# Attention and two MLP layers in fp32: the first head filled by engines, V sums read earlier in two queues, and the first two MLP tiles split earlier

## The chip, the core and the metric

The kernel runs on one core of one Trainium2 chip. A core has five engines with a queue of instructions each: TensorE (PE in the profile; its weight loads are PEld), VectorE (DVE), ScalarE (ACT), GpSimd (POOL) and SyncE (SP, which here only issues DMAs). Each engine takes its instructions in the order in which they are written, and the order between engines is kept by semaphores. The metric is the device time of one run in microseconds (us). The kernel before takes 796.54 us, the median of three runs (796.53 to 796.62).

## The reference

```python
q_bits = (einsum('bhsd,dk->bhsk', q, proj) > 0)      # k_bits likewise, 6 bits
mask = q_bucket[:, :, :, None] == k_bucket[:, :, None, :]
scores = where(mask, matmul(q, k.T) / sqrt(D), -1e9)
attn = exp(scores - max(scores)); attn /= (sum(attn) + 1e-9)
x = matmul(attn, v)            # B 2, H 8, S 768, D 64 -> 1536 tokens x 512
h = x @ w_in1                  # 512 -> 2048
x = (h * tanh(softplus(h))) @ w_out1       # 2048 -> 512
h = x @ w_in2
P = a0 + a1*h + a2*h**2 + a3*h**3;  Q = 1 + |b0|*|h| + |b1|*h**2
out = (P / (Q + 1e-6)) @ w_out2
```

## The kernel before

All products are made in split precision: a value is written as a rounded high part and a low part (`_hi`, `_lo`), and a product takes two or three matmuls of the parts. So every value that a matmul reads costs one instruction for the high part (mostly on ScalarE) and one for the low part (VectorE or GpSimd).

**Attention.** The 16 heads go in pairs (i, s) with s 0 or 1. `q` and `k` of a pair are loaded transposed (`q_raw`, `k_raw`, 128 rows = two heads of 64) and split into `q_hi, q_lo, k_hi, k_lo`. Twelve matmuls with the signs' projection (`bit_sums`, L424) and a comparison (`bucket_bits`, L806) give the bucket bits `code`, GpSimd scales them (`scale_code`, L964). The scores of a head take two matmuls per half row block with the operand pairs `qb`/`kb` and `qa`/`ka`. These four tensors hold high and low parts one above the other, 64 rows each, and the bits below: six copies of 64 rows (`spread_part`, L329) and two of 12 rows (`spread_code`, L340) put them there, all as DMAs on SyncE's queue. TensorE waits for all eight (`spread[s]`) before a head's first scores.

A head has six row tiles t. For each, VectorE copies the masked scores out with their maximum (`row_max`, L814), ScalarE takes the exponential (`exp`, L615), TensorE transposes (L463), ScalarE and VectorE split the transposed tile (`high_probs` L633, `low_probs` L825; GpSimd does tile 3 from `y_f`), and TensorE multiplies with V (`probs_v`, L483) into the one bank `ps_o`, once per half of the rows. The bank holds the sums of high and low V in two halves of the partitions: ScalarE copies one of them out (`out_part`, L642), VectorE adds the other (`out_sum`, L834, giving `x_f`), and only then may the next `probs_v` start to write the bank (`xf_ok`). In the order written by hand, `row_max` and `exp` run two tiles ahead and `scores` three. GpSimd splits the next pair's q and k (`split_qk`, L953 to L960) in the first head of each pair, and waits with it until the spread copies of the pair at hand have landed. The first and last pairs are written out, the others are a loop.

**MLP.** Three chunks of 512 tokens, 16 tiles f of 128 hidden columns, twice (two layers). Tile f: 12 matmuls (`hidden`, L548 to L550) into a bank, the activation over ScalarE, VectorE and GpSimd, the split of g into `g_hi` (ScalarE, `high_hidden`, L733) and `g_lo` (GpSimd, `low_hidden`, L1057), and 12 matmuls four tiles later (`output`, L575 to L577 in layer 0). TensorE makes tiles 0 and 1 inside the last head (`EARLY`), tiles 2 to 4 after it, and then `output(0)`, tile 5, `output(1)`, tile 6, and so on. In ScalarE's and GpSimd's order the split of tile f - 1 stands at the end of step f. GpSimd's step f is `first_front` (two multiplies, L1037 and L1040), the split of tile f - 1, and from f = 2 on a weight split (L1075).

## Time and profile before

| what | value |
| --- | --- |
| median of three runs | 796.54 us |
| profiled execution, its own time | 793.63 us |
| its span, first to last instruction | 791.8 us |
| TensorE busy | 764.4 us, 97% |
| VectorE, ScalarE, GpSimd busy | 85%, 74%, 73% |
| mean granted TensorE clock | 0.993 |
| share of TensorE in the chain that ended last | 91% |

The span is what the trace covers; the profiled execution's own time is 1.8 us longer. A busy TensorE counts each matmul with its run through the array, so the next one starts before the last one's end. The 40 slices of the page show where TensorE falls below 9 tenths and where its clock does:

```profile
PE   4899999999999899999999999999999999999998
PEclk8999999999999999999999999999999999999999
```

### The profile page before, as it was taken

What the parts mean: (1) busy time and instruction counts of PE and PEld (TensorE: products, weight loads), DVE (VectorE), ACT (ScalarE), POOL (GpSimd) and SP (SyncE); (2) the same over time, 40 slices, a digit from 0 to 9 for tenths busy, and PEclk for the clock granted to TensorE, in tenths of its full rate; (3) what the DMA queues carried; (4) which work ended last, traced back from release to release, by engine and by line L of the source; (5) the groups of instructions that cost most, each with busy time, mean ns of one, the idle gap of its engine ahead of it and who ended that gap; (6) DMA issues with size and microseconds to landing.
All of it is one profiled execution on the core that took longest, in us unless ns stands there. A gap on an engine that the chain in (4) does not pass through costs nothing.

```text
span 791.8 us, 12539 instructions
## 1 busy us (share of the span) xinstructions
PE 764.4 (97%) x3792; PEld 650.8 (82%) x3792; DVE 674.2 (85%) x747; ACT 585.2 (74%) x1073; POOL 579.1 (73%) x475
## 2 busy tenths in 40 slices
PE   4899999999999899999999999999999999999998
PEld 3799999999988788888888888888888888888886
DVE  3788888888886899988888789979999898859984
ACT  2688889888896677757655667779888787668774
POOL 2557676686653799978876699978987687747864
PEclk8999999999999999999999999999999999999999
DMA  7647547557340033100000012221200100010001
GB/s 201 152 99 185 153 105 180 141 119 183 83 118 1 16 91 107 53 1 2 1 0 1 1 46 61 62 74 36 71 26 1 54 1 0 1 42 13 1 1 53
DMA packets 35757, 50.19 MB, mean 63 GB/s; under 512 B 3840, under 2 KB 20480, under 8 KB 35712
## 3 DMA queue, kind: packets, MB, share of 16 engines
q1 hardware_dynamic: 35712, 49.63, 24.2%
q8 instruction: 23, 0.38, 0.2%
q14 instruction: 22, 0.18, 0.1%
HBM read 26.42 MB, written 3.15 MB: 37 GB/s over the span
## 4 chain that ended last, share of the span: by engine, by line
PE 91%; issue 2%; DVE 2%; ACT 1%; SPq 1%; DMA 1%; POOL 1%; DVEq 0%; ACTq 0%; POOLq 0%
PE bank L549 11%; PE bank L550 11%; PE bank L548 11%; PE ps_o L483 9%; PE ps_t L463 6%; PE ps_s L448 6%; PE bank L575 6%; PE bank L576 6%; PE bank L577 6%; PE bank L583 6%; PE bank L585 6%; PE bank L584 6%; PE ps_r L424 2%; DVE x_f L834 1%; SPq L329 1%
## 5 line engine op out<-in xcount | busy, mean ns | idle before, releaser
L1057 POOL TENSOR_TENSOR g_lo<-t_g,g_hi 128x512 fp32r<-128x512 f32 x96 | 125.2, 1304 | 68.6 <-ACT g_hi L733 68.6
L904 DVE RECIPROCAL bank<-t_d 128x512 f32<-128x512 f32 x48 | 160.9, 3351 | 15.7 <-ACT t_d L707 15.6
L915 DVE RECIPROCAL bank<-t_e 128x512 f32<-128x512 f32 x48 | 160.8, 3350 | 1.5 <-POOL t_e L1049 1.5
L814 DVE TENSOR_SCALAR_CACHE_REDUCE prob<-ps_s 128x768 f32<-128x768 f32 x96 | 91.6, 955 | 22.9 <-PE ps_s L448 20.3
L615 ACT ACTIVATE prob<-prob,nmax 128x768 f32<-128x768 f32 x96 | 90.3, 941 | 11.8 <-DVE prob L814 11.8
L550 PE MATMUL bank<-x_hi,w_b 128*128 128x512 f32 x240 | 94.7, 395 | 0.0
L549 PE MATMUL bank<-x_lo,w_b 128*128 128x512 f32 x240 | 94.7, 395 | 0.0
L548 PE MATMUL bank<-x_hi,w_b 128*128 128x512 f32 x240 | 94.7, 395 | 0.0
L825 DVE TENSOR_TENSOR pt_lo<-ps_t,pt_hi 128x384 fp32r<-128x384 f32 x160 | 81.4, 550 | 12.4 <-ACT pt_hi L633 11.6
L633 ACT ACTIVATE pt_hi<-ps_t 128x384 fp32r<-128x384 f32 x160 | 69.8, 490 | 29.2 <-PE ps_t L463 29.0
L463 PE MATMUL ps_t<-tab,prob 128*128 128x128 f32 x576 | 79.2, 273 | 0.8 <-DVE pt_lo L825 0.8
L707 ACT ACTIVATE t_d<-t_u,cst 128x512 f32<-128x512 f32 x48 | 34.8, 724 | 60.4 <-POOL t_u L1037 38.8
L733 ACT ACTIVATE g_hi<-t_g 128x512 fp32r<-128x512 f32 x96 | 59.9, 624 | 24.7 <-DVE t_g L918 24.7
L1037 POOL TENSOR_TENSOR t_u<-t_u,t_e 128x512 f32<-128x512 f32 x48 | 63.0, 1313 | 17.9 <-ACT t_u L696 17.3
L448 PE MATMUL ps_s<-kb,qb 128*128 128x384 f32 x192 | 68.7, 358 | 5.1 <-DMA ka<-code 5.1
L1049 POOL TENSOR_TENSOR t_e<-t_d,t_e 128x512 f32<-128x512 f32 x48 | 63.3, 1319 | 13.8 <-ACT t_d L721 13.8
L463 PEld LDWEIGHTS ps_t<-tab,prob 128*128 128x128 f32 x576 | 68.1, 140 | 5.2 <-issue 1.7
L1040 POOL TENSOR_TENSOR t_g<-t_g,t_u 128x512 f32<-128x512 f32 x48 | 66.5, 1386 | 6.9
L448 PE MATMUL ps_s<-ka,qa 128*128 128x384 f32 x192 | 65.7, 342 | 0.0
L1052 POOL TENSOR_TENSOR t_g<-t_g,t_u 128x512 f32<-128x512 f32 x48 | 62.2, 1295 | 0.0
L912 DVE TENSOR_TENSOR t_g<-bank,t_g 128x512 f32<-128x512 f32 x48 | 32.9, 685 | 28.5 <-ACT t_u L726 28.5
L548 PE MATMUL bank<-x_hi,w_a 128*128 128x512 f32 x144 | 56.3, 391 | 0.0
(123 smaller groups left out, 2077.2 us busy)
## 6 DMA issues: line engine op xcount, KB each, us to landing
w_raw<-moe_w_in_dram SPq DMA_DIRECT2D x32, 256.0 KB, 2.7
w_raw<-moe_w_out_dram SPq DMA_DIRECT2D x32, 256.0 KB, 2.8
q_raw<-q_dram SPq DMA_DIRECT2D x8, 384.0 KB, 4.2
k_raw<-k_dram SPq DMA_DIRECT2D x8, 384.0 KB, 4.6
qb<-q_hi SPq DMA_DIRECT2D x16, 192.0 KB
qa<-q_hi SPq DMA_DIRECT2D x16, 192.0 KB
qb<-q_lo SPq DMA_DIRECT2D x16, 192.0 KB
kb<-k_hi SPq DMA_DIRECT2D x16, 192.0 KB
```

The lines of the kernel that those rows point to most:

```text
L448: z = mm(ps_s[:, t % 2, o, 0:HALF], x[:, s, t * P:(t + 1) * P], y[:, s, half_cols[o]], start=m == 0, stop=m == 1)
L463: z = tr(ps_t[:, o, kt * P:(kt + 1) * P], prob[:, t % 3, (o * OT + kt) * P:(o * OT + kt + 1) * P], ident)
L483: z = mm(ps_o[:, 0:HALF], va[:, s, kt, :], y[:, c, kt, :, :].rearrange("p t q -> p (t q)"), start=j == 0, stop=j == 2 * QT - 1)
L548: mm(z, whi, hi, start=k == 0, stop=False)
L549: mm(z, whi, lo, start=False, stop=False)
L550: x = mm(z, wlo, hi, start=False, stop=k == KT - 1)
L615: fn(prob[:, t % 3, :], prob[:, t % 3, :], ACT.Exp, bias=nmax[:, j:j + 1], scale=-1.0, accum_out=rsum[:, t, s:s + 1]).then_inc(ex_ok, 1)
L814: nc.vector.tensor_scalar(prob[:, t % 3, :].rearrange("p (o k) -> p o k", o=2), ps_s[:, t % 2, :, 0:HALF], MASKED, FAR, ALU.min, ALU.min, ...
L825: tt(of_tile(pt_lo, t, o), by_key(ps_t[:, o, 0:HALF]), of_tile(pt_hi, t, o).bitcast(F32), ALU.subtract).then_inc(ptl_ok, 1)
L904: nc.vector.reciprocal(inverse[:, :], t_d[:]).then_inc(rc_ok, 1)
L915: nc.vector.reciprocal(inverse[:, :], t_e[:, j, :]).then_inc(rc_ok, 1)
L1057: tt(g_lo[:, f % 4, :], t_g[:, f % 2, :], g_hi[:, f % 4, :].bitcast(F32), ALU.subtract).then_inc(gl_ok, 1)
```

## The change

It has three parts. (1) The first head's `qa, qb, ka, kb` are no longer filled by DMAs: ScalarE makes two of the 64-row copies and both 12-row copies into `qa`, VectorE makes one 64-row copy, GpSimd three and the 12-row copies into `ka`, each multiplied by -BIG on the way. TensorE waits for these ten instructions in place of the eight DMAs. SyncE issues V's first load right behind the table, then the second head's six spread copies, the second pair's q and k, and the second head's bits. VectorE fills a tile with ones first of all, and TensorE runs 16 matmuls of 384 columns on it before the bit sums and 8 behind them; nothing reads what they write. (2) In all later heads `out_part` stands ahead of `exp` in ScalarE's order, and `out_sum` ahead of `row_max` in VectorE's. (3) At MLP tiles 1 and 2 of the first chunk, the split of the tile before stands in the middle of the step: on ScalarE ahead of `t_d`, on GpSimd between its two multiplies.

```diff
+PARTS_ACT, PARTS_DVE, PARTS_POOL = 4, 1, 5
+WARM = (16, 8)
+        def hurried(layer, c, f):
+            return layer == 0 and opening(c) and f in (1, 2)
 SP:
             sp.dma_start(tab[:], table).then_inc(tab_ld, 16)
+            load_v(0)
+            sp.sem_inc(spread[0], DIST)
             for n in range(2):
                 sp.wait_ge(qk_hi, n + 1)
                 for part in ((0, 1), (3, 4))[n]:
-                    spread_part(0, part)
+                    spread_part(1, part)
                 sp.wait_ge(qk_lo, n + 1)
-                spread_part(0, (2, 5)[n])
-            load_v(0)
+                spread_part(1, (2, 5)[n])
+            load_qk(1)
             sp.wait_ge(code_ok, 1)
-            spread_code(0)
-            load_qk(1)
-            spread_head(0, 1)
             spread_code(1)
 PE:
-                if t == 0:
+                if first(i, s) and t == 0:
+                    pe.wait_ge(part_act, PARTS_ACT)
+                    pe.wait_ge(part_dve, PARTS_DVE)
+                    pe.wait_ge(part_pool, PARTS_POOL)
+                elif t == 0:
                     pe.wait_ge(spread[s], DIST * i + DIST)
+            def warm_up(count):
+                for m in range(count):
+                    mm(ps_o[:, 0:HALF], ones[:, 0:P], ones[:, P:P + HALF], start=True, stop=True)
             def prologue():
+                pe.wait_ge(warm_ok, 1)
+                warm_up(WARM[0])
                 pe.wait_ge(c_dve, SETUP)
                 for n in range(2):
                     for half, bank in enumerate((ps_r, ps_t[:, 0, :])):
                         bit_sums(0, half, n, bank)
+                warm_up(WARM[1])
 ACT:
+                act.wait_ge(qk_hi, 2)
+                fn(ka[0:D, 0, :], k_hi[0:D, :].bitcast(F32), ACT.Copy).then_inc(part_act, 1)
+                fn(qb[0:D, 0, :], q_hi[0:D, :].bitcast(F32), ACT.Copy).then_inc(part_act, 1)
+                act.wait_ge(z_ok, 2)
+                for half in range(2):
+                    act.wait_ge(r_ok, half + 1)
+                    fn(qa[D:D + ROWS, 0, half_cols[half]], code[0:ROWS, half_cols[half]].bitcast(F32),
+                       ACT.Copy).then_inc(part_act, 1)
...
                     high_probs(i, s, t)
+                    if t == 2 and not first(i, s):
+                        out_part(*before(i, s), 1)
+                    if t == 5:
+                        out_part(i, s, 0)
                     ahead(exp, i, s, t + 2)
...
                 chunk_before(0, c, f)
+                if hurried(0, c, f):
+                    high_hidden(0, c, f - 1)
                 act.wait_ge(u_ok, n + 1)
 DVE:
+                nc.vector.memset(ones, 1.0).then_inc(warm_ok, 1)
+                dve.wait_ge(qk_lo, 2)
+                nc.vector.tensor_scalar(kb[0:D, 0, :], k_lo[0:D, :].bitcast(F32), 1.0, None,
+                                        ALU.mult).then_inc(part_dve, 1)
...
+                    if t in (0, 3) and not first(i, s):
+                        out_sum(*before(i, s), t // 3)
                     ahead(row_max, i, s, t + 2)
 POOL:
+                for n, (dst, src, sent, value) in enumerate(((qa[0:D, 0, :], q_hi, qk_hi, 1), (qb[D:P, 0, :], q_lo, qk_lo, 1),
+                                                             (kb[D:P, 0, :], k_hi, qk_hi, 2))):
+                    pool.wait_ge(sent, value)
+                    if n:
+                        pool.wait_ge(part_pool, n)
+                    ts(dst, src[0:D, :].bitcast(F32), 1.0, 1.0, ALU.mult, ALU.mult).then_inc(part_pool, 1)
                 pool.wait_ge(z_ok, 2)
+                for half in range(2):
+                    pool.wait_ge(r_ok, half + 1)
+                    pool.wait_ge(part_pool, 3 + half)
+                    ts(ka[D:D + ROWS, 0, half_cols[half]], code[32:32 + ROWS, half_cols[half]].bitcast(F32), -BIG, 1.0,
+                       ALU.mult, ALU.mult).then_inc(part_pool, 1)
...
                 tt(t_u[:, j, :], t_u[:, j, :], t_e[:, j, :], ALU.mult).then_inc(u_ok, 1)
+                if hurried(0, c, f):
+                    low_hidden(0, c, f - 1)
                 pool.wait_ge(h_cp, n + 1)
```

The order of GpSimd's queue at the start, before (the cleared parts of `qa` and `ka`, the bits, V, then the next pair's q):

```order
L1002 MEMSET qa 64x1536
L1003 MEMSET ka 64x1536
L964 ISA
L964 TENSOR_SCALAR code<-code,tab 128x768
L973 TENSOR_SCALAR va<-v_raw 128x6x64
L975 TENSOR_TENSOR va<-v_raw,va 128x6x64
L953 TENSOR_SCALAR q_hi<-q_raw 128x768
```

and after:

```order
L1035 MEMSET qa 64x1536
L1036 MEMSET ka 64x1536
L1042 ISA
L1042 TENSOR_SCALAR qa<-q_hi 64x768
L1042 TENSOR_SCALAR qb<-q_lo 64x768
L1042 TENSOR_SCALAR kb<-k_hi 64x768
L1047 TENSOR_SCALAR ka<-code 12x384 x2
L997 TENSOR_SCALAR code<-code,tab 128x768
L1006 TENSOR_SCALAR va<-v_raw 128x6x64
```

Five copies stand ahead of the scaling of the bits, which the second head's bits and everything behind it on GpSimd follow.

VectorE's queue in the first pair, second head, at its tile 3 (`prob,nmax` is `row_max`, `x_f` is `out_sum`), before:

```order
L825 TENSOR_TENSOR pt_lo<-ps_t,pt_hi 128x3x128 x2
L814 TENSOR_SCALAR prob,nmax<-ps_s 128x768
L834 TENSOR_TENSOR x_f<-ps_o,o_part 64x384
L814 TENSOR_SCALAR prob,nmax<-ps_s 128x768
L825 TENSOR_TENSOR pt_lo<-ps_t,pt_hi 128x3x128 x2
L820 RECIPROCAL rinv<-rinv 128x12
```

and after:

```order
L854 TENSOR_TENSOR pt_lo<-ps_t,pt_hi 128x3x128 x2
L863 TENSOR_TENSOR x_f<-ps_o,o_part 64x384
L843 TENSOR_SCALAR prob,nmax<-ps_s 128x768 x2
L854 TENSOR_TENSOR pt_lo<-ps_t,pt_hi 128x3x128 x2
L849 RECIPROCAL rinv<-rinv 128x12
```

The sum has moved ahead of one `row_max`; the same holds at tile 0 of every head but the first.

GpSimd's queue over the first MLP tiles, before (`t_u`, `t_g` are the two multiplies of a tile, `x_lo` the last attention outputs):

```order
L1037 TENSOR_TENSOR t_u<-t_u,t_e 128x512
L1040 TENSOR_TENSOR t_g<-t_g,t_u 128x512
L997 TENSOR_TENSOR x_lo<-y_f,x_hi 128x384 x2
L1057 TENSOR_TENSOR g_lo<-t_g,g_hi 128x512
L1037 TENSOR_TENSOR t_u<-t_u,t_e 128x512
L1040 TENSOR_TENSOR t_g<-t_g,t_u 128x512
L1057 TENSOR_TENSOR g_lo<-t_g,g_hi 128x512
L1075 TENSOR_TENSOR w_b<-w_raw,w_b 128x512
```

and after:

```order
L1084 TENSOR_TENSOR t_u<-t_u,t_e 128x512
L1106 TENSOR_TENSOR g_lo<-t_g,g_hi 128x512
L1089 TENSOR_TENSOR t_g<-t_g,t_u 128x512
L1030 TENSOR_TENSOR x_lo<-y_f,x_hi 128x384 x2
L1084 TENSOR_TENSOR t_u<-t_u,t_e 128x512
L1106 TENSOR_TENSOR g_lo<-t_g,g_hi 128x512
L1089 TENSOR_TENSOR t_g<-t_g,t_u 128x512
L1124 TENSOR_TENSOR w_b<-w_raw,w_b 128x512
```

The first `g_lo` has moved ahead of one multiply and two `x_lo`, the second ahead of one multiply.

## Rows read from the trace of the kernel before

**Rows 1.** The waits of TensorE over the whole span: who, whom, us in total, times, longest.
```profile
PE ps_s L448 <- DMA ka<-code: 5.1, 1, 5.1
...
PE ps_o L483 <- DVE x_f L834: 4.7, 14, 0.4
...
PE ps_r L424 <- POOL q_lo L956: 3.3, 1, 3.3
...
PE bank L575 <- issue: 2.3, 1, 2.3
...
PE ps_o L483 <- ACT y_f L633: 1.2, 2, 1.0
```

**Rows 2.** The timeline of the start: start us, us, engine, line, operation, count, idle before.
```profile
5.46 0.96 DVE L856 SCALAR_TENSOR_TENSOR q_lo<-q_raw,q_hi 128x768 fp32r<-128x768 f32 x1 [1.29 <-ACT q_hi L654]
...
9.82 0.62 DVE L806 TENSOR_SCALAR code<-ps_r,tab 128x384 fp32r<-128x384 f32 x1 [2.32 <-PE ps_r L424]
...
13.03 0.76 SPq L340 DMA_DIRECT2D ka<-code  x1
...
15.34 0.69 PE L448 MATMUL ps_s<-kb,qb 128*128 128x384 f32 x1 [5.10 <-DMA ka<-code]
...
17.02 0.96 DVE L814 TENSOR_SCALAR_CACHE_REDUCE prob<-ps_s 128x768 f32<-128x768 f32 x1 [6.06 <-PE ps_s L448]
...
21.08 0.85 SPq L340 DMA_DIRECT2D ka<-code  x1
...
24.58 0.83 POOL L953 TENSOR_SCALAR q_hi<-q_raw 128x768 fp32r<-128x768 f32 x1 [8.71 <-DMA ka<-code]
...
28.14 0.44 PE L424 MATMUL ps_r<-q_hi,pjm 128*128 128x384 f32 x1 [3.27 <-POOL q_lo L956]
```

**Rows 3.** The table of stretches: busy time, clock (PEclk), DMA share, at start and MLP start.
```profile
11.00:15.34 4.34, 0.00 (x1) 0.01 (x1) 0.00 (x0) 0.00 (x0) 1.88 (x3) 0.72 0.74 180
...
15.34:20.15 4.81, 4.81 (x17) 4.43 (x18) 2.35 (x5) 1.87 (x3) 0.53 (x1) 0.55 0.97 287
...
266.40:272.20 5.80, 3.52 (x9) 2.70 (x9) 4.63 (x4) 3.57 (x7) 5.66 (x6) 0.71 0.00 0
```

**Rows 4.** The chain of waits, a scores group in it: start us, us, what.
```profile
29.59 0.70 PE ps_s L448 x4
```

**Rows 5.** The timeline of one pair, around the V sum of a head's end.
```profile
134.96 0.95 PE L483 MATMUL ps_o<-pt_lo,va 128*128 128x384 f32 x4
...
136.76 0.48 ACT L642 ACTIVATE o_part<-ps_o 64x384 f32<-64x384 f32 x1
...
137.78 0.56 DVE L834 TENSOR_TENSOR x_f<-ps_o,o_part 64x384 f32<-64x384 f32 x1
...
138.40 0.98 PE L483 MATMUL ps_o<-pt_hi,va 128*128 128x384 f32 x4 [0.43 <-DVE x_f L834]
```

**Rows 6.** The timeline, GpSimd's multiply without and beside a VectorE instruction.
```profile
270.04 1.29 POOL L1040 TENSOR_TENSOR t_g<-t_g,t_u 128x512 f32<-128x512 f32 x1
...
280.68 1.56 POOL L1040 TENSOR_TENSOR t_g<-t_g,t_u 128x512 f32<-128x512 f32 x1
```

**Rows 7.** The table of stretches, 20 us of the loop over pairs.
```profile
130.00:150.00 20.00, 19.35 (x129) 18.20 (x128) 16.99 (x35) 17.54 (x41) 16.90 (x15) 1.00 0.58 127
```

**Rows 8.** The timeline of the first MLP tiles.
```profile
265.15 0.61 ACT L733 ACTIVATE g_hi<-t_g 128x512 fp32r<-128x512 f32 x1
...
267.39 1.28 POOL L1057 TENSOR_TENSOR g_lo<-t_g,g_hi 128x512 fp32r<-128x512 f32 x1
...
268.77 0.65 PE L575 MATMUL bank<-g_hi,w_a 128*128 128x512 f32 x1 [2.27 <-issue]
...
276.74 1.30 POOL L1057 TENSOR_TENSOR g_lo<-t_g,g_hi 128x512 fp32r<-128x512 f32 x1
```

**Rows 9.** The chain of waits, matmuls behind the stall and at full clock.
```profile
269.42 0.43 PE bank L576
...
272.66 0.23 PE bank L575
```

More of the change, by code:

```diff
@@ L97, in build @@
         pj = y_f[:, KT - 1, 0:2 * P].rearrange("p (n m) -> p n m", n=2)
+        ones = y_f[:, 0, 0:(P + HALF) // 2].bitcast(BF16)
         ab = sb("ab", [P, 8], F32)
@@ L164, in build @@
         code_ok, z_ok = sem("code_ok"), sem("z_ok")
+        part_act, part_dve, part_pool = sem("part_act"), sem("part_dve"), sem("part_pool")
+        warm_ok = sem("warm_ok")
         vh_ok, v_ok = sem("vh_ok"), sem("v_ok")
@@ L667, in head @@
                         first_front(0, 0)
-                    if t == 2 and not first(i, s):
-                        out_part(*before(i, s), 1)
-                    if t == 5:
-                        out_part(i, s, 0)
                     if (s, t) in ((0, 3), (1, 4)) and not opening(i):
@@ L783, in step @@
                     out_high(PAIRS - 1, 1)
-                if b := back(layer, c, f, 1):
+                if not hurried(layer, c, f) and (b := back(layer, c, f, 1)):
                     high_hidden(*b)
@@ L868, in head @@
                         bucket_bits(i + 1, s)
-                    if t in (0, 3) and not first(i, s):
-                        out_sum(*before(i, s), t // 3)
                     if t == s + 1 and not opening(i):
@@ L1003, in prologue @@
                 nc.gpsimd.memset(ka[D:P, :, :].bitcast(F32), 0.0).then_inc(z_ok, 1)
-                pool.wait_ge(z_ok, 2)
+                for n, (dst, src, sent, value) in enumerate(((qa[0:D, 0, :], q_hi, qk_hi, 1), (qb[D:P, 0, :], q_lo, qk_lo, 1),
[4 more added lines that the diff above has]
+                    ts(dst, src[0:D, :].bitcast(F32), 1.0, 1.0, ALU.mult, ALU.mult).then_inc(part_pool, 1)
+                pool.wait_ge(z_ok, 2)
+                for half in range(2):
[3 more added lines that the diff above has]
+                       ALU.mult, ALU.mult).then_inc(part_pool, 1)
+                pool.wait_ge(part_act, PARTS_ACT)
+                pool.wait_ge(part_dve, PARTS_DVE)
+                pool.wait_ge(part_pool, PARTS_POOL)
                 scale_code(0)
@@ L1064, in step @@
                     out_low(PAIRS - 1, 1)
-                if layer == 0 and (b := back(layer, c, f, 1)):
+                if layer == 0 and not hurried(layer, c, f) and (b := back(layer, c, f, 1)):
                     low_hidden(*b)
```

## The prediction

> **What bounds the kernel now.** I read the busy shares first: TensorE is busy 97% of the span and is 91% of the chain that ended last, so only what makes TensorE wait, or run at a lower clock, can be won; shorter work of another engine wins nothing by itself. Then TensorE's own waits [rows 1]: one of 5.1 us for the DMAs that fill the first head's operands, one of 3.3 us for `q_lo` of the second pair, one of 2.3 us (shown as issue) ahead of the first `output`, and sixteen short ones, 4.7 + 1.2 us, ahead of `probs_v`. The timeline of the start [rows 2] shows the first two at their places, the clock of three stretches [rows 3] shows that TensorE ran at a mean of 0.55 of full speed behind the first wait and at 0.71 around the third. These stretches mix the two levels, 1.2 and 2.4 GHz. The three parts of the change aim at three different sets of these waits, so I price them apart.
>
> **Part 1, the start.** The pitch of a 384-column matmul at 2.4 GHz is 0.70 / 4 = 0.175 us [rows 4]; at 1.2 GHz twice that. `q_lo` is made at 5.46 for 0.96 us [rows 2] and `k_lo` right behind it, to 7.5; nothing of this is removed. The twelve bit matmuls before end in the comparison at 9.82 [rows 2]. With the clock up they are short enough that only k's matmuls stand behind `k_lo`: three of 0.175 from 7.6, and some 0.3 through the array, so the first comparison could be at 8.45 and the second could end at 9.6. Then the copies of 12 rows and 384 columns, two in a row on ScalarE and two on GpSimd. No row shows one; a copy of 64x384 by ScalarE takes 0.48 [rows 5] and a comparison of 384 columns 0.62 [rows 2], and below nothing they can't be, as the last one follows the last comparison. I take 0.5, the nearest row. The last ends at 10.2 and the first scores would start at 10.35. The 64-row copies cost ScalarE two and GpSimd three of about 0.83 (GpSimd's 128x768 copy [rows 2]) and end near 8.2, beside the bit sums.
>
> Against this stands GpSimd beside VectorE. A GpSimd multiply takes 1.29 us alone and 1.56 beside a two-input VectorE subtract, 0.27 more [rows 6]. Here `q_lo`, `k_lo` and a copy meet three GpSimd copies, where GpSimd was idle before. I put 0.27 on two of these meetings, 0.55 us, on the chain to the bits: scores at 10.9 instead of 15.34, a gain of 4.45. The Trainium skill (SBUF — State Buffer, Who interferes with whom) goes further: a VectorE instruction with two SBUF inputs and a GpSimd instruction that reads SBUF exclude each other for the whole instruction, whichever comes second. The first form of that costs what the rows show; the second would hold `k_lo` and VectorE's copy for up to two GpSimd copies of 0.83, and is the third rival.
>
> The first `row_max` follows the scores' start by 1.68 us [rows 2]; at full clock 0.70 + 0.25 = 0.95 would do, and a little more is won on the next tile: 0.85 in all. That asks for the sixteen idle matmuls: at 0.35 each they last 5.6 us from about 1.1, if the clock does not rise under them, and end near 6.7, at the time of `q_lo`; so they cost nothing, unless the clock stays down, and then 0.2.
>
> Now the wait for the second pair's `q_lo`. TensorE was there at 28.14 - 3.27 = 24.87 [rows 2] and is there at 24.87 - 4.45 - 0.85 = 19.57. GpSimd's split starts when the second head's bits have landed. Its own copies end near 10.8, scaling takes 0.9, and SyncE issues the second copy of the bits at about 12.9. From that issue to GpSimd's start it took 3.5 us (21.08 to 24.58) with two loads and six copies ahead of it in the queue, and 2.3 us (13.03 to 15.34) with less [rows 2]. In the new order the same two loads and six copies stand ahead, but most issued long before; I take 3.0, start 15.9, and 3.56 us of split as before (24.58 to 28.14): 19.45. The wait is gone by a hair. TensorE passes this place at 19.6 instead of 28.14, a gain of **8.5 us**. Best case (no meeting cost, DMA 2.3): 9.1. Worst case (GpSimd's copies in full, clock down, DMA 3.5): 6.5. What is late next is VectorE, which does `row_max` and `pt_lo` of each tile in turn from its first one on, with small waits of TensorE that exist already. V's load is issued some 7 us earlier, far ahead of its first reader.
>
> **Part 2, V sums first.** The sixteen waits ahead of `probs_v` sum to 5.9 us [rows 1]. Each is longer than its row says, as a group of four matmuls is shown with 0.98 us [rows 5] where the chain charges 0.70 [rows 4]; measured by the pitch the typical one is 0.16 longer, 16 x 0.16 = 2.6, so 8.5 us is the most. At the place shown [rows 5] V's matmuls end at 135.91, but ScalarE first does an exponential and copies at 136.76; VectorE first does a `row_max` and adds at 137.78 to 138.34, and TensorE starts at 138.40. In the new order the copy runs from 135.95 to 136.45, the sum from 136.6 (VectorE's `pt_lo` ends then) to 137.2, and TensorE, free at 137.8, does not wait: 0.6 won. The price is that `exp` and `row_max` come about 0.45 later. Both run two tiles ahead, so TensorE does not ask for them at once, but `pt_lo` and `pt_hi` stand behind them, and TensorE's next but one transpose waits for those. VectorE and ScalarE have 2.5 to 3 us free in 20, TensorE 0.65 [rows 7]. In even heads' tile 0 and in the last head I see room; at tile 3 of odd heads, seven places of about 0.37, ScalarE also has a weight split and the sums' guard, `pt_hi` comes later, and I expect most of the gain to turn into a wait for `pt_lo` at the next transposes. 8.5 less 7 x 0.36 leaves **6.0 us**. Ends: 8.5 if nothing comes late, 1 if the late `pt_lo` eats nearly all. A new idle wait on VectorE for `o_part` is possible at every place, and behind it in its queue are `row_max` and `pt_lo`.
>
> **Part 3, the first MLP tiles.** TensorE is ready for `output(0)` at 268.77 - 2.27 = 266.5; `g_lo` of tile 0 is made at 267.39 to 268.67 [rows 8]. With `g_hi` directly behind ScalarE's copy of tile 1 (about 263.2) instead of at 265.15, `g_lo` stands behind one GpSimd multiply, 264.1 to 265.4. The stall of 2.27 goes, with 1.1 to spare. Behind it the clock was down: nine matmuls of 512 columns at 0.43 instead of 0.23 [rows 9], 1.8 us, in the stretch with a mean clock of 0.71 [rows 3]. Without a stall I expect it to stay up, as it does through the shorter waits of the loop (1.00 [rows 7]). That is 4.1. What is late next: TensorE does 48 matmuls to `output(2)` and is there at 266.5 + 48 x 0.23 = 277.6; `g_lo` of tile 2 ends at 278.04 [rows 8], not earlier than before, since GpSimd does the same work up to it, perhaps 0.2 later. A new stall of some 0.7 with the semaphores. Later tiles gain on GpSimd again. I take **3.3 us**; ends 2.2 (the clock falls all the same) and 4.1.
>
> **The sum.** 8.5 + 6.0 + 3.3 = 17.8. The profiled execution took 793.63 us, 1.8 more than its span; less 17.8 it is 775.8. The three timed runs' median is 796.54, 2.9 above the profiled one, with no part of the kernel to put that on, so I carry the difference over: 796.54 - 17.8 = 778.7 us.
>
> **The rivals.** First: the V sums' waits move instead of going. VectorE's 0.45 of delay meets TensorE at `pt_lo`, part 2 gives 1 instead of 6: 783.7. For it speaks that three engines are near full in the loop [rows 7], against it the 2.5 us free. Second: the idle matmuls do not bring the clock up, or it falls again in the pause before the scores, as it did in the pause of the 5.1 us wait (0.72 to 0.55 [rows 3]): the bits come 1.4 later and the scores run at half speed, 0.85 and a little more: 781.6. Third: GpSimd's copies hold VectorE in full, the scores start at 11.9: about 1 us more, 779.7. Fourth: the second head's bits land late because SyncE's queue and the DMA engines are busy with more at once, and a wait of 1 to 3 us for `q_lo` stays: 780.7. Fifth, on the other side: VectorE and ScalarE now stop in order at `o_part` in every head. If TensorE's V matmuls are late for them, VectorE idles, `pt_lo` slips, TensorE is later still and so is the next V sum. There are 31 such places; the other parts give 11.8, so it decides from 0.38 us per place on, and at 0.6 (a `row_max` in part) it costs 18.6: 803. At the shown place the copy is ready 0.15 ahead of VectorE, so it should not.
>
> **How the numbers follow.** Forecast 0.5 (own range 776 to 781), first rival 0.2, second 0.1, third 0.08, fourth 0.07, fifth 0.05. The range 773 to 786 reaches from the best ends of parts 1 and 2 to past the first rival, and leaves out the fifth and mixtures of several misses. Within 0.2% (1.6 us, about what a measurement of this kernel can tell from no change) or slower comes only from the fifth: faster 0.95, same 0.02, slower 0.03.
>
> **What would show it.** Right: the first scores near 10.9 with a pitch of 0.175, the wait for `q_lo` under 0.5, VectorE's `q_lo` or `k_lo` a little longer than 0.96; no wait for `x_f` in even heads' tile 0, a few for `pt_lo`; no clock below 1 after the start; a wait of 0.3 to 1 us ahead of the third `output`, none ahead of the first. Wrong: waits for `x_f` as many as before, scores at half clock, or a clock dip where the MLP starts.

## The result, and the profile after

| what | before | after |
| --- | --- | --- |
| median of the timed runs | 796.53 us (4 runs, 794.47 to 796.62) | 776.67 us (4 runs, 776.43 to 778.28) |
| ratio, with its 95% interval | | 0.9771 [0.9755, 0.9788] |
| profiled execution, its span | 793.63 us, 791.8 us | 776.82 us, 775.0 us |
| mean granted TensorE clock | 0.993 | 1.000 |

The changed kernel is 2.3% faster; 778.7 us was forecast. On another chip the two medians were 795.27 and 777.39 us (9 and 5 runs, ratio 0.978 [0.9765, 0.9795]): 17.9 us between them, against 19.9 on the first chip and 16.8 between the two profiled executions.

The slices of the page of after, TensorE busy and its granted clock:

```profile
PE   8999999999999999999999999999999999999998
PEclk9999999999999999999999999999999999999999
```

The 8 in slice 14, the start of the MLP, is a 9 now, and the first slice of the clock has gone from 8 to 9. The first slice of TensorE has gone from 4 to 8, but much of that is idle matmuls. The clock's first digit says nothing of the first microseconds: the 16 idle matmuls stand 0.32 us apart (5.30 us in all, below), which is the lower level, and yet the row counts them as full. The level ahead of the first change on record is not in it. The same goes for the mean of 1.000.

The waits of TensorE in after (who, whom, us in total, times, longest), which answer to [rows 1]:

```profile
PE ps_o L503 <- DVE y_f L872: 1.5, 1, 1.5
PE ps_t L475 <- DVE pt_lo L854: 0.9, 3, 0.4
...
PE bank L594 <- POOL g_lo L1106: 0.2, 1, 0.2
```

The 5.1 us for the DMA, the 4.7 for `x_f` in 14 places, the 3.3 for `q_lo` and the 2.3 of issue are gone. The 1.5 us at the top is the start of the idle matmuls, which wait for VectorE's ones. `pt_lo` is not new, it was 0.8 us in three places before. What is new is small: one `g_lo`, 0.4 for a `row_max` of the first head, 0.3 for the `ka` of the first scores, and 0.2 each for the second head's bits and for `q_lo`.

The timeline of the start in after (start us, us, engine, line, operation, count, idle before), which answers to [rows 2]:

```profile
1.46 5.30 PE L503 MATMUL ps_o<-y_f 128*128 128x384 bf16 x16 [1.46 <-DVE y_f L872]
...
5.46 0.83 POOL L1042 TENSOR_SCALAR qa<-q_hi 64x768 fp32r<-64x768 f32 x1 [1.96 <-ACT q_hi L673]
5.48 1.61 DVE L886 SCALAR_TENSOR_TENSOR q_lo<-q_raw,q_hi 128x768 fp32r<-128x768 f32 x1 [1.30 <-ACT q_hi L673]
...
7.01 0.95 DVE L886 SCALAR_TENSOR_TENSOR k_lo<-k_raw,k_hi 128x768 fp32r<-128x768 f32 x1
...
7.17 1.48 POOL L1042 TENSOR_SCALAR qb<-q_lo 64x768 fp32r<-64x768 f32 x1 [0.89 <-DVE q_lo L886]
...
9.26 0.62 DVE L835 TENSOR_SCALAR code<-ps_r,tab 128x384 fp32r<-128x384 f32 x1 [0.19 <-PE ps_r L432]
...
11.33 0.41 PE L460 MATMUL ps_s<-kb,qb 128*128 128x384 f32 x1 [0.35 <-POOL ka L1047]
...
13.33 0.76 SPq L349 DMA_DIRECT2D ka<-code  x1
...
16.36 0.83 POOL L986 TENSOR_SCALAR q_hi<-q_raw 128x768 fp32r<-128x768 f32 x1 [2.43 <-DMA ka<-code]
...
19.98 0.44 PE L432 MATMUL ps_r<-q_hi,pjm 128*128 128x384 f32 x1 [0.18 <-POOL q_lo L989]
```

The scores start at 11.33 instead of 15.34, and the second pair's bit sums at 19.98 instead of 28.14. The first `code` is only 0.56 earlier, 9.26 against 9.82, where 8.45 was possible: `q_lo`, which began within 0.02 us of before, took 1.61 us instead of 0.96, beside a copy of GpSimd that began 0.02 earlier, and GpSimd's next copy took 1.48 instead of 0.83 beside `k_lo`. How much of the way from the forecast 10.9 to 11.33 this explains stands further below.

The table of stretches of after: 20 us of the loop, which answers to [rows 7], and the start of the MLP, which answers to the third row of [rows 3]:

```profile
130.00:150.00 20.00, 20.00 (x134) 19.39 (x134) 18.12 (x39) 17.30 (x40) 13.82 (x13) 1.00 0.49 125
250.00:266.00 16.00, 15.77 (x69) 12.53 (x68) 13.16 (x8) 11.59 (x21) 15.86 (x14) 1.00 0.12 34
```

In the loop the table shows no idle time of TensorE at all any more; rests that are shorter than a matmul's run through the array do not show in it, and the experiments will find some. Where the MLP starts, the clock stays at 1.00 (0.71 before). GpSimd is busy for 15.86 of 16 us there, so it is what the next wait comes from.

To say how much each part brought, the distance between three fixed points of TensorE's stream is compared, all from the timeline:

| point | before | after | moved by | forecast |
| --- | --- | --- | --- | --- |
| bit sums of the second pair | 28.14 | 19.98 | 8.16 | 8.5 (part 1) |
| first matmul of the MLP | 246.65 | 233.52 | 13.13, so 4.97 more | 6.0 (part 2) |
| first matmul of `output(2)` | 281.53 | 264.70 | 16.83, so 3.70 more | 3.3 (part 3) |

Behind `output(2)` nothing moves: the spans differ by 16.8. The forecast sum was 17.8.

### The profile page after: what moved, and what is told of

The parts are those of the page before. It is cut to its first block, busy times and chain, and to the rows that moved or that the text cites. A ratio compares the mean times of both kernels' runs of the same rounds, so it can differ in the third digit from the quotient of the medians.

```text
span 775.0 us, 12598 instructions
## 1 busy us (share of the span) xinstructions
PE 766.8 (99%) x3816; PEld 649.0 (84%) x3816; DVE 673.9 (87%) x749; ACT 590.0 (76%) x1077; POOL 583.9 (75%) x480
## 4 chain that ended last, share of the span: by engine, by line
PE 65%; POOL 2%; issue 0%; ACT 0%; POOLq 0%
PE bank L568 11%; PE bank L569 11%; PE bank L567 11%; PE bank L602 6%; PE bank L604 6%; PE bank L603 6%; PE bank L594 6%; PE bank L595 5%; PE bank L596 5%; POOL t_g L1089 1%; POOL t_u L1084 0%; POOL x_lo L1030 0%; POOL g_lo L1106 0%; POOL w_b L1124 0%; ACT t_u L723 0%
## 5 line engine op out<-in xcount | busy, mean ns | idle before, releaser
L652 ACT ACTIVATE pt_hi<-ps_t 128x384 fp32r<-128x384 f32 x160 | 70.7, 490 | 20.0 <-PE ps_t L475 19.9
L475 PE MATMUL ps_t<-tab,prob 128*128 128x128 f32 x576 | 83.3, 278 | 1.7 <-DVE pt_lo L854 0.9
L475 PEld LDWEIGHTS ps_t<-tab,prob 128*128 128x128 f32 x576 | 65.8, 140 | 14.0 <-DVE pt_lo L854 6.3
```

Source lines behind the costliest of these rows:

```text
L475: z = tr(ps_t[:, o, kt * P:(kt + 1) * P], prob[:, t % 3, (o * OT + kt) * P:(o * OT + kt + 1) * P], ident)
```

## The experiments

Each run is timed against before on its own chip. The chips and runs differ by a microsecond or so, so the spans of the profiled executions and the fixed points are what is compared; after's span is 775.0 (774.5 in its repetition at the end), so half a microsecond between two spans is no more than one and the same kernel shows. From the MLP's first matmul to the end of the span nine of the twelve profiled executions with part 3 take 541.5 us (within 0.1).

**Part 1 undone.** The reverse of the diff's part 1, in core:

```diff
-                for n, (dst, src, sent, value) in enumerate(((qa[0:D, 0, :], q_hi, qk_hi, 1), ...
-            def warm_up(count):
-                    spread_part(1, part)
+                    spread_part(0, part)
+            spread_code(0)
+            load_qk(1)
+            spread_head(0, 1)
```

> Part 1 undone (first head filled by DMAs, no idle matmuls), parts 2 and 3 kept. Theory A, the three parts add up: the span rises from 775.0 by the 8.2 us that the second pair's bit sums came earlier (28.14 to 19.98), to 783.2, and the wait for the DMA (5.1) and the wait for q_lo (3.3) are back. Rival B, part of the 8.2 would have been given back later without part 1 (the waits in the loop depend on when pair 0 ends): span under 781.

Measured: 787.33 us, ratio 0.9906 [0.9889, 0.9922], span 784.9. That is 1.7 us above theory A and the opposite of rival B. So part 1 is worth 9.9 us beside the two others, more than the 8.16 that the first table shows. The timeline of TensorE in this run, at the second pair's bit sums, and a row of its table of stretches:

```profile
28.56 0.44 PE L428 MATMUL ps_r<-q_hi,pjm 128*128 128x384 f32 x1 [3.04 <-POOL q_lo L962]
...
29.20 1.32 PE L467 MATMUL ps_t<-tab,prob 128*128 128x128 f32 x6
```

```profile
29.36:32.77 3.41, 3.41 (x14) 3.41 (x13) 0.94 (x2) 1.90 (x4) 3.29 (x3) 0.50 0.11 25
```

TensorE waited 3.04 us for `q_lo` as in before, and 0.8 us after it had started again its clock fell to the lower of its two levels, 1.2 GHz (granted clock 0.50): scores of 0.52 instead of 0.34 each, 0.32 apart instead of 0.175, six transposes in 1.32 instead of 0.82, up to 32.77. In before, the same wait of 3.27 us [rows 2] was followed by none of this. From these bit sums to the next ones this run took 8.93 us, before 7.45. So what before's profile shows as a wait of 3.3 us costs 3.3 or about 1.5 more, by whether the clock falls, and part 1 takes away the risk with the wait. 0.4 us of the 9.9 is there at these bit sums already (28.56 against 28.14 of before); half of that is `q_lo`, which began 0.21 later behind its load.

**Part 2 undone**: both engines' order as before.

```diff
 ACT:
                     high_probs(i, s, t)
-                    if t == 2 and not first(i, s):
-                        out_part(*before(i, s), 1)
-                    if t == 5:
-                        out_part(i, s, 0)
                     ahead(exp, i, s, t + 2)
...
+                    if t == 2 and not first(i, s):
+                        out_part(*before(i, s), 1)
+                    if t == 5:
+                        out_part(i, s, 0)
 DVE:
-                    if t in (0, 3) and not first(i, s):
-                        out_sum(*before(i, s), t // 3)
                     ahead(row_max, i, s, t + 2)
...
+                    if t in (0, 3) and not first(i, s):
+                        out_sum(*before(i, s), t // 3)
```

> Part 2 undone (out_part behind exp, out_sum behind row_max), parts 1 and 3 kept. Theory A: between the second pair's bit sums and the first MLP matmul the kernel after is 5.0 us shorter than before, so the span rises to 780.0 and the waits for x_f ahead of probs_v (14 to 16 of them) are back. Rival B: the shorter start had removed some of these waits anyway, and the swap is worth under 3.5: span below 778.5.

Measured: 783.01 us, ratio 0.9854 [0.9838, 0.987], span 779.9. Theory A: the waits for `x_f` are back, 4.6 us in 14 places. Part 2 is worth 4.9 (5.4 against after's repetition), and a pair of the loop takes 28.42 us in after and 28.90 here. One head's second half, in TensorE's timeline of this run and then of after:

```profile
121.59 0.87 PE L475 MATMUL ps_t<-tab,prob 128*128 128x128 f32 x6
123.39 0.97 PE L495 MATMUL ps_o<-pt_hi,va 128*128 128x384 f32 x4 [0.22 <-DVE x_f L863]
124.20 0.82 PE L475 MATMUL ps_t<-tab,prob 128*128 128x128 f32 x6
...
126.25 0.82 PE L475 MATMUL ps_t<-tab,prob 128*128 128x128 f32 x6
...
128.29 0.82 PE L475 MATMUL ps_t<-tab,prob 128*128 128x128 f32 x6
130.24 0.98 PE L495 MATMUL ps_o<-pt_hi,va 128*128 128x384 f32 x4 [0.43 <-DVE x_f L863]
131.38 0.38 PE L475 MATMUL ps_t<-tab,prob 128*128 128x128 f32 x2
```

```profile
119.89 0.87 PE L475 MATMUL ps_t<-tab,prob 128*128 128x128 f32 x6
...
122.00 0.82 PE L475 MATMUL ps_t<-tab,prob 128*128 128x128 f32 x6
...
124.35 1.01 PE L475 MATMUL ps_t<-tab,prob 128*128 128x128 f32 x6
...
126.60 0.84 PE L475 MATMUL ps_t<-tab,prob 128*128 128x128 f32 x6
...
129.08 1.01 PE L475 MATMUL ps_t<-tab,prob 128*128 128x128 f32 x6
```

Read the starts. Old order: 121.59 to 124.20 is 2.61, after 2.11: 0.50 won at the first sum. 128.29 to 131.38 is 3.09, after 126.60 to 129.08 is 2.48: 0.61 won at the second. Between them 124.20 to 128.29 is 4.09, and after 4.60: 0.51 given back, in two steps of 0.30 and 0.21, and no idle time is printed for either of them. A group of six transposes that takes 1.01 instead of 0.82 has such a rest inside. So of the 1.11 won at these two sums 0.51 turns into rests of TensorE right between them, ahead of transposes that need the later `pt_lo`.

The pairs do not bring it evenly. From the second pair's bit sums (19.81 here) to the first MLP matmul (238.36) this run takes 5.01 us longer than after. The five equal pairs of the loop (48.86 to 193.24 here, 48.33 to 190.44 in after) hold 2.27 of that; from there to the MLP, mainly the last pair, it is 2.04 (45.12 here, 43.08 in after). The last pair has no next one to prepare; that this is why it gains more is argued, not tested.

**One half of part 2 at a time.** ScalarE's copy early and VectorE's sum where it was, and then the reverse:

```diff
 DVE (first run):
-                    if t in (0, 3) and not first(i, s):
-                        out_sum(*before(i, s), t // 3)
                     ahead(row_max, i, s, t + 2)
...
+                    if t in (0, 3) and not first(i, s):
+                        out_sum(*before(i, s), t // 3)
 ACT (second run):
                     high_probs(i, s, t)
-                    if t == 2 and not first(i, s):
-                        out_part(*before(i, s), 1)
-                    if t == 5:
-                        out_part(i, s, 0)
                     ahead(exp, i, s, t + 2)
...
+                    if t == 2 and not first(i, s):
+                        out_part(*before(i, s), 1)
+                    if t == 5:
+                        out_part(i, s, 0)
```

> The kernel after, with VectorE's part of the new order undone: the sum of the V products stands behind the row maximum again, while ScalarE's copy of the other half stays ahead of its exponential. Part 2 as a whole is worth 4.9 us (783.0 without it, 776.7 to 777 with it). Theory A (VectorE's row maximum ends last before the sum, so the early copy alone frees nothing): 782 to 783, TensorE's waits for the sums back at about 4.6 us in 14, and perhaps 0.3 us lost because the exponentials are later. Theory B (ScalarE's copy was what the sum waited for, and the row maximum lay beside it): 778 to 779, waits for the sums under 1.5 us.

> The kernel after, with ScalarE's part of the new order undone: its copy of one half of the V products stands behind the exponential again, while VectorE's sum stands ahead of the row maximum, so VectorE stops for the copy. Theory A (the sum then starts right behind the copy, 0.4 us earlier than in the old order, TensorE's wait goes, VectorE has the idle time to spare): 778 to 780, VectorE's idle time ahead of the sum about 0.5 us in each of 31 places, few waits of TensorE for the sums, some more for the low parts. Theory B (VectorE idle at every place makes its row maxima and low parts late and TensorE loses more than it wins; the fifth rival of the prediction made real): 784 or more, TensorE waits for the low parts of the probabilities 4 us and more.

Measured: ScalarE alone 782.23 us, ratio 0.9854 [0.9839, 0.9869], span 779.7, `x_f` waits 5.2 us in 15 places. VectorE alone 792.22 us, ratio 0.9974 [0.9964, 0.9983], span 789.8. With both old it was 779.9, with both new 775.0. So ScalarE's half by itself brings 0.2, which is less than two runs of one kernel differ by, VectorE's half by itself costs 9.9, and the two together bring 4.9: the effects don't add. For the first run theory A held, for the second theory B. The waits of TensorE in the second run, and of VectorE:

```profile
PE ps_t L475 <- DVE pt_lo L854: 8.8, 25, 0.6
```

```profile
DVE x_f L863 <- ACT o_part L661: 22.1, 30, 0.8
```

The waits for `x_f` did go (0.9 us are left, in 2 places), as theory A said, and VectorE stands idle for `o_part` 30 times, 0.74 us each. What is behind it in its queue is late, and TensorE waits for `pt_lo` 25 times. One such place in the timeline of this run:

```profile
95.30 0.49 ACT L661 ACTIVATE o_part<-ps_o 64x384 f32<-64x384 f32 x1
...
95.91 0.55 DVE L863 TENSOR_TENSOR x_f<-ps_o,o_part 64x384 f32<-64x384 f32 x1 [0.60 <-ACT o_part L661]
...
96.38 0.94 DVE L843 TENSOR_SCALAR_CACHE_REDUCE prob<-ps_s 128x768 f32<-128x768 f32 x1
```

The row maximum that used to run while ScalarE copied now starts at 96.38, behind 0.60 of rest and 0.55 of sum. In after, the same copy stands ahead of the exponential, and `x_f` is not among the waits of VectorE that the view of after lists.

**Part 3 undone.**

```diff
-            return layer == 0 and opening(c) and f in (1, 2)
+            return layer == 0 and opening(c) and f < 0
```

> Part 3 undone (g of MLP tiles 0 and 1 split at the end of the next step), parts 1 and 2 kept. Theory A: from the first MLP matmul to output(2) the kernel after is 3.7 us shorter than before, so the span is 778.7, with a wait of 2.3 us ahead of the first output and matmuls of 512 columns at a pitch of 0.43 behind it. Rival B, the clock falls at another moment and stays up behind the same wait: 777.1.

Measured: 780.37 us, ratio 0.9822 [0.9805, 0.9838], span 777.8. Theory A by its mechanism, the span 0.9 below its 778.7. From the first MLP matmul to `output(2)` it took 34.72 us, in after 31.18: part 3 is worth 3.54. The span shows 2.8 of it, since this run comes to the first MLP matmul 0.7 us earlier (232.84 against 233.52), as after's repetition does (232.99), whose code is that of after. Its timeline and its table of stretches there:

```profile
254.96 0.76 PE L594 MATMUL bank<-g_hi,w_a 128*128 128x512 f32 x1 [2.28 <-issue]
255.52 0.63 PE L595 MATMUL bank<-g_lo,w_a 128*128 128x512 f32 x1
```

```profile
250.00:260.00 10.00, 7.72 (x28) 5.91 (x27) 7.76 (x4) 7.28 (x13) 9.71 (x10) 0.83 0.00 0
```

Both halves of the term are there: the stall of 2.28, then matmuls 0.43 apart instead of 0.23.

**The early split for one more tile.**

```diff
-            return layer == 0 and opening(c) and f in (1, 2)
+            return layer == 0 and opening(c) and f in (1, 2, 3)
```

> The kernel after, with the early split of the tile before at MLP tiles 1, 2 and 3 of the first chunk in place of 1 and 2. Theory A (the 0.42 us that TensorE loses ahead of the third group of output products is the low part of tile 2 standing behind one multiply of GpSimd): the wait ahead of the third group goes, the third group starts 0.4 us earlier, 776.3. Theory B (GpSimd is the bound of this stretch, so the wait moves to the next group, for the low part of tile 3, or the next tile's second multiply is late for ScalarE and VectorE): the same 776.7, with a wait of 0.3 to 0.6 us one or two groups later.

Measured: 777.56 us, ratio 0.9786 [0.9772, 0.9801], span 775.7. Theory B. Here `output(2)` starts 30.78 us behind the first MLP matmul (31.18 in after), without a wait. `output(3)` starts 36.82 behind it (36.85 in after), with this row in the timeline:

```profile
269.84 0.50 PE L594 MATMUL bank<-g_hi,w_a 128*128 128x512 f32 x1 [0.28 <-POOL g_lo L1106]
```

The wait was passed on by one group, and the 0.4 us with it. From the first MLP matmul to the end this run takes 1.2 us longer than after. 0.8 of it is one wait in the second layer for VectorE's `t_g`; the same wait came in the run with only sixteen idle matmuls (below), whose MLP is that of after, so it is not put down to this edit. What brings it is open.

**No idle matmuls, and only the first sixteen.**

```diff
-WARM = (16, 8)
+WARM = (0, 0)
...
-WARM = (16, 8)
+WARM = (16, 0)
```

> Change complete but without the 16 and 8 idle matmuls (the tile of ones is still written). Theory A, the clock is what they buy: the bit sums run at a pitch of 0.33 instead of 0.175, the codes come 1.0 to 1.7 later, the first scores start at 12.5 and run at half clock, span 777 to 778. Rival B, GpSimd's copies set the start of the scores and the first head is bound by VectorE anyway: the span rises by less than 0.7, to at most 775.7.

> The kernel after with the 8 idle matmuls between the bit sums and the first scores left out, the 16 ahead of the bit sums kept. Theory A (the bit sums alone keep the clock through a pause of 1.5 to 2 us, as in the run without any idle matmul, whose scores ran at full speed 1.9 us after bit sums at half speed): the scores run at a pitch of 0.175, 776.7. Theory B (the 8 are what carries the clock over the pause): scores at 0.32 to 0.35 each, 0.85 to 1.2 us later by row tile 2, 777.0 to 777.9.

Measured: without any, 777.82 us, ratio 0.9785 [0.9769, 0.9801], span 775.6; with the first sixteen 776.95 us, ratio 0.977 [0.9757, 0.9784], span 775.8. TensorE's timeline without any:

```profile
10.50 0.52 PE L432 MATMUL ps_t<-k_lo,pjm 128*128 128x384 f32 x1
10.82 0.52 PE L432 MATMUL ps_t<-k_hi,pjm 128*128 128x384 f32 x1
12.73 0.41 PE L460 MATMUL ps_s<-kb,qb 128*128 128x384 f32 x1 [1.39 <-POOL ka L1047]
12.98 0.34 PE L460 MATMUL ps_s<-ka,qa 128*128 128x384 f32 x1
13.15 0.34 PE L460 MATMUL ps_s<-kb,qb 128*128 128x384 f32 x1
```

The bit sums run at the lower level (0.32 apart), the scores behind a rest of 1.4 us at the higher one (0.175 apart). Theory A of the first run held for the bit sums and not for the scores' clock, and the span of 775.6 is the one that rival B named. So the sixteen do raise the clock for the bit sums, and bring the scores forward by 1.40 us; the eight are not what keeps it up. Of the 1.40, 1.06 is left at the second pair's bit sums (21.04 against 19.98) and 0.6 at the MLP (234.15 against 233.52; 1.2 against the repetition's 232.99). The second pair's wait for `q_lo` is not there in this run; what else makes up for it in the first pairs was not followed. In the run with sixteen the first scores came at 12.17, but its loads landed later and `k_lo` met a copy of GpSimd, so its start says nothing of the eight. Their pitch was 0.175 behind a rest of 1.70 us, as theory A of that run had it, and the MLP starts at 233.33, no later than in after: the eight could be left out.

**GpSimd held back at the start**: both of its copies wait for `q_lo`, ScalarE makes the third.

```diff
-PARTS_ACT, PARTS_DVE, PARTS_POOL = 4, 1, 5
+PARTS_ACT, PARTS_DVE, PARTS_POOL = 5, 1, 4
...
+                fn(kb[D:P, 0, :], k_hi[0:D, :].bitcast(F32), ACT.Copy).then_inc(part_act, 1)
...
-                for n, (dst, src, sent, value) in enumerate(((qa[0:D, 0, :], q_hi, qk_hi, 1), (qb[D:P, 0, :], q_lo, qk_lo, 1),
-                                                             (kb[D:P, 0, :], k_hi, qk_hi, 2))):
+                for n, (dst, src, sent, value) in enumerate(((qa[0:D, 0, :], q_hi, qk_lo, 1), (qb[D:P, 0, :], q_lo, qk_lo, 1))):
```

> The kernel after, with GpSimd's copies at the start held back: its two 64-row copies both wait for VectorE's low part of q, and the third one is ScalarE's now. Theory A (an instruction of GpSimd that reads the on-chip memory and one of VectorE with two inputs from it hold each other up in full, so VectorE's low part of q took 1.61 us beside GpSimd's copy, where it takes 0.96 alone): VectorE's low part of q takes 0.96 again, the comparisons come 0.5 to 0.65 earlier, the first scores at 10.7 to 10.9 instead of 11.33, 776.1 to 776.4. Theory B (the 1.61 is something else, as the landing of q's load): it stays at 1.5 to 1.6 and the scores at 11.3 or later, since ScalarE has a copy more: 776.7 to 777.2.

Measured: 777.07 us, ratio 0.9789 [0.9767, 0.9811], span 775.0. Its timeline:

```profile
5.80 0.96 DVE L887 SCALAR_TENSOR_TENSOR q_lo<-q_raw,q_hi 128x768 fp32r<-128x768 f32 x1 [1.61 <-ACT q_hi L673]
...
6.79 0.96 DVE L887 SCALAR_TENSOR_TENSOR k_lo<-k_raw,k_hi 128x768 fp32r<-128x768 f32 x1
6.85 1.60 POOL L1042 TENSOR_SCALAR qa<-q_hi 64x768 fp32r<-64x768 f32 x1 [3.34 <-DVE q_lo L887]
...
8.82 0.62 DVE L836 TENSOR_SCALAR code<-ps_r,tab 128x384 fp32r<-128x384 f32 x1
...
11.04 0.41 PE L460 MATMUL ps_s<-kb,qb 128*128 128x384 f32 x1 [0.49 <-POOL ka L1047]
...
16.80 0.84 POOL L987 TENSOR_SCALAR q_hi<-q_raw 128x768 fp32r<-128x768 f32 x1 [3.17 <-DMA ka<-code]
...
20.41 0.44 PE L432 MATMUL ps_r<-q_hi,pjm 128*128 128x384 f32 x1 [0.92 <-POOL q_lo L990]
```

Theory A held for the start: `q_lo` takes 0.96 again. From its start it is 3.02 us to the first `code` instead of 3.78 (0.76 less) and 5.24 to the first scores instead of 5.85; the load was 0.3 later, so the scores stand at 11.04 and not at 10.7 to 10.9. But the second pair's bit sums are not earlier, and the time is that of after and not theory A's. They wait 0.92 for GpSimd's `q_lo`, whose split begins when the second head's bits have landed. The copy of these bits was issued at 13.05, 0.28 earlier than in after, and the split began at 16.80, 0.44 later. Measured from the start of the first `q_lo`, the split begins 11.00 us behind it, in after 10.88. So 0.6 us at the first scores buys nothing, because the landing of the bits did not follow their issue. That the DMAs ahead of them set it is argued from these times, not tested.

**The weight split behind the high parts of tile 4**, by itself and with the last edit:

```diff
                     high_probs(i, s, t)
+                    if t == 4 and s == 1 and not isinstance(i, int):
+                        act.wait_ge(wo_ld[0], 16 * i)
+                        fn(w_a[:, i - 1, 2, :], w_raw[:, 0, 1, :], ACT.Copy).then_inc(w_hi, 1)
...
-                    if t in (0, 3) and s == 1 and not isinstance(i, int):
+                    if t == 0 and s == 1 and not isinstance(i, int):
```

> The kernel after, with one instruction of ScalarE moved: in the second head of each pair of the loop the split of the output weight (0.63 us) stands behind the high parts of tile 4 and no longer ahead of them. Theory A (TensorE's gap of 0.3 us ahead of the transposes of tile 5 in these six places is VectorE's low part, held up by ScalarE's high part behind the weight split; the three rests of about that size are all that the V sums in the new order left behind in the loop): the gap goes, the pair takes 28.12 instead of 28.42 us, 6 x 0.3 = 1.8 us less, 775.0. Theory B (ScalarE is full there, so the exponential behind the moved split is 0.6 later and the gap appears at the next pair's first transposes or grows): 776.7 or up to 1 us more.

> The two moves together: the weight split behind the high parts of tile 4, and GpSimd with two copies at the start that wait for VectorE's low part of q, ScalarE with the third. Theory A (the two lie at different places and add): 0.1 to 0.4 us less than the weight split's move alone, so 774.7 if that gives 775.0; this would be the best version. Theory B (what is won at the first scores is waited for again at the second pair's bit sums, whose q part GpSimd makes late behind a DMA, so it adds nothing): the same time as the weight split's move alone.

Measured: 778.56 us, ratio 0.9788 [0.9772, 0.9803], span 777.6; with both edits 777.12 us, ratio 0.9779 [0.9762, 0.9796], span 775.3. A pair takes 28.56 us in both, 0.14 more than after. Theory B for the first run. With both edits the MLP starts 0.4 us earlier than with the first alone (233.82 against 234.22), but its first `q_lo` began 0.46 earlier, so nothing is left for the second edit: theory B here too. The rows of the first run's timeline that answer to 124.35 and 126.60 of after:

```profile
124.18 0.92 PE L475 MATMUL ps_t<-tab,prob 128*128 128x128 f32 x6
126.69 1.01 PE L475 MATMUL ps_t<-tab,prob 128*128 128x128 f32 x6 [0.20 <-DVE pt_lo L855]
```

The rest ahead of tile 5's transposes is gone (they start 2.05 us behind the ones before, as in the old order; 2.35 in after), the one behind it is larger: 2.51 us between the two starts, 2.25 in after. ScalarE has no place in this head for 0.63 us that TensorE doesn't see. The span of 777.6 holds another 1.9 us that is not the kernel's order: the last matmul is at 772.13 and the final store took that much longer to end than in after.

**After once more**, unchanged, with the last three runs:

> The kernel after, unchanged, on the same chip as the three other runs of this call, as their measure. All theories: 776.3 to 777.2, its span 774.6 to 775.2 and the time 1.6 to 2.0 above its span; the starts of the loads may move it by 0.3.

Measured: 777.39 us, ratio 0.978 [0.9765, 0.9795], span 774.5, both just outside what was expected. No version that was tried is clearly faster than the changed kernel; the one with only sixteen idle matmuls is level with it (ratio 0.977).

## Why the prediction was right, and where it was not

The time lies in the range and 2.0 us below the forecast, on the first chip. Against the spans the sum was 1.0 too large (16.8 came of 17.8), and the difference of the medians was 19.9. Step by step:

- **The carry-over of 2.9 us** from the profiled execution to the median was the largest miss in the last line. In the sets given here before's executions lie between 792.85 and 796.62; its profiled one, 793.63, was low, and after's was not. After's median is 0.15 below its profiled execution. The profiled execution less the sum, 775.8, was 0.9 too low; with the carry-over the forecast came 2.0 too high. The two misses pull in opposite directions, the sum 1.0 down and the carry-over 2.9 up, so that the forecast is off by only 2.0 is in part luck. What makes one execution of before take 793 and another 796 us is not shown. Its mean granted clock varied as well, from 0.991 to 0.998 in the executions listed on the other chips, where after's is 0.999 or 1.000, but the longest were not those with the lowest clock.
- **Part 1, 8.5 forecast, 8.16 measured.** The path was the one forecast: scores early at full pitch, TensorE and `q_lo` of the second pair meeting at 19.6 (19.98), the copy of the bits issued at 12.9 (13.33) with 3.0 us to GpSimd's start (13.33 to 16.36). By terms, 4.01 came of 4.45 at the first scores, 1.06 of 0.85 on the way from them to the second pair's bit sums, and 0.18 of the wait stayed. The term that was mis-sized is the meetings of GpSimd and VectorE: two at 0.27 each were put in, and one alone cost 0.65 (`q_lo` 1.61 for 0.96) while the other cost `k_lo` nothing (0.95). That their sum of 0.55 came near was luck. Without a meeting the way from `q_lo` to the first `code` is 3.02 us (GpSimd held back), and the forecast had 2.99, so its base was sound. Of the 0.43 between 10.9 and 11.33, 0.26 stands at the first `code` (9.26 against 8.45 + 0.55). The other 0.17 lies behind it: GpSimd's second copy of bits does not follow the second `code`, made at 10.40, but its own first copy, which ends at 10.53, and starts at 10.68. The row that the 0.27 rested on was misread. A multiply of 1.56 instead of 1.29 [rows 6] looked like a price for sharing; it is most of what was left of VectorE's instruction when the multiply began (last section). The third rival's mechanism was the true one for `q_lo`, though `k_lo` was not held and the scores came at 11.33, not at its 11.9. The fourth rival's wait for `q_lo` was 0.18 us in after and 0.42 in its repetition, not 1 to 3; it came to 0.92 where the start before it was made faster.
- **The idle matmuls** were given 1.4 for the bits and more for the scores' pitch in the second rival. The first scores did come 1.40 later without them, but their pitch did not change, and 0.6 to 1.2 us is left at the MLP where the rival had 2.9.
- **Part 2, 6.0 forecast, 4.97 measured.** That each sum costs more than its printed wait was right: 0.50 and 0.61 at the two places shown, and by the same reading 0.16 and 0.10 at the pair's other two, where no wait is printed: 1.37 a pair. That some of it turns into waits for `pt_lo` was right too, but I put these at one place in each odd head with 0.36. There are four: 0.30 and 0.21 behind the first sum shown, 0.22 and 0.17 behind the second, 0.90 a pair. So the failed step is the share that moves, two thirds of what is won in a pair of the loop, where the forecast had 0.36 of about 1.06. The last pair, where I saw room, did bring more than the others (2.04 us from its bit sums to the MLP). The first rival's mechanism is in all of it, but does not take 5 of the 6 us.
- **The fifth rival** was put at 0.05, and at 0.6 us a place. With ScalarE's half left out it came true: 9.9 us, VectorE idle 0.74 us at 30 places. My reason against it, that the copy is ready 0.15 ahead of VectorE, rests wholly on ScalarE's half, and holds only with it.
- **Part 3, 3.3 forecast, 3.70 measured** (3.54 by the undoing). The stall and the clock came as the two halves of 4.1; the new stall ahead of `output(2)` was 0.40 (31.18 against 30.78 in the three-tile run), not 0.7. It doesn't go away with one more early split; it moves on, as GpSimd is full.

## What to carry to other kernels

Moving a sum that reads another engine's result ahead in its own queue paid here only with the producer's instruction moved ahead as well; one half of such a pair can cost twice what the pair brings, so test halves before dropping one as useless. A wait that the profile prints is not its cost: compare the starts at fixed points of the bounding engine's stream, since here rests of up to 0.30 us stood in it with nothing printed, and a fall of the clock behind the wait is charged elsewhere. And when a wait is removed by moving the work of a full engine, look one group on: the same time stands there.

## What the runs showed of the hardware

**VectorE and GpSimd hold each other up in full.** A subtract of VectorE that reads two tensors in on-chip memory took 1.61 us beside a GpSimd copy of 0.83 that began 0.02 earlier, in after and in the nine other runs with the same order, and 0.96 when the copy was held back. The other way round, a GpSimd copy of 0.83 took 1.48 and 1.60 when it began 0.16 and 0.06 behind such a subtract, which itself took its usual 0.95 and 0.96. In each case the second one ends about when the two durations in a row would end (5.46 + 0.83 + 0.96 = 7.25; it ended at 7.09). Where less of the first one is left, less is paid; in before's timeline, beside the multiply of [rows 6] (280.68, 1.56), and in after's:

```profile
280.13 0.96 DVE L929 TENSOR_TENSOR w_b<-w_raw,w_b 128x512 fp32r<-128x512 f32 x1
```

```profile
261.46 0.79 DVE L962 TENSOR_TENSOR w_b<-w_raw,w_b 128x512 fp32r<-128x512 f32 x1
261.85 1.56 POOL L1089 TENSOR_TENSOR t_g<-t_g,t_u 128x512 f32<-128x512 f32 x1
```

0.41 and 0.40 us of the subtract were left when the multiply began, and both times the multiply took 0.27 more than alone, 0.14 less than what was left, much as in the pairs above.

The Trainium skill (SBUF — State Buffer, Who interferes with whom) states an exclusive hold for the whole instruction, by whichever starts first. The traces agree, to within the 0.13 to 0.16 us by which each pair is shorter than its sum.

**The clock behind a rest of TensorE.** It fell in or behind rests of 2.27 us (before, at the MLP), 2.28 (part 3 undone), 3.04 (part 1 undone) and 5.1 (before, start), and did not behind 3.27 us (before, second pair) nor behind 1.70 (the first sixteen only). Behind the 1.39 without idle matmuls it was up where it had been down. So the length of the rest alone did not decide in these runs; what else did is open.

**The end of the span.** From the start of the last matmul to the end it was 3.6 us in 13 of the 14 profiled executions, and 5.5 in one (the weight split moved), with the same store behind it. That is 0.2% of the time from one transfer.
